# Per-head matmuls on halves of TensorE's columns, scores and values in one visit

## What was changed

**S and V per head.** Each pair's matmul becomes two, one per head, with 64 weight columns each. Head 0's result goes to partitions 0 to 63, head 1's to 64 to 127. In the built program these matmuls have a tile of 128 rows by 64 columns of the array, at column 0 or column 64; all others, the turn too, keep 128 by 128. S streams the same 96 keys for each head; V streams the 64 columns of its own head instead of 128. S and V are now 16 passes each. The halves alternate: pair 0 head 0, pair 0 head 1, pair 1 head 0, and so on.

**Order.** V of group i and S of group i+2 are now one stage, "VS". A run has g+2 visits with S or V and g with A, where it had 3g (g groups). `spread` thus has 14 stages where it had 18, and 10 where it had 12: in a run of 6 groups S0, S1, A0, VS0, A1 stand behind chunks 0, 2, 4, 6, 8.

**Banks.** V writes `ps_b` (256 columns), which A uses too; `ps_a` has scores alone. S waits only for the scores before it (`masked`), V no longer waits for `ps_a`, and A waits for the rest of the group before (`x_ready`).

**Reading.** As each head's result is on its own partitions, `round_x` and `rest_x` are one instruction of 128 partitions each instead of two of 64.

```diff
-    for i in range(groups - 2):
-        order += [("A", i), ("V", i), ("S", i + 2)]
-    return order + [("A", groups - 2), ("V", groups - 2), ("A", groups - 1), ("V", groups - 1)]
+    for i in range(groups):
+        order += [("A", i), ("VS" if i + 2 < groups else "V", i)]
+    return order
...
+            def scores(G, slot, batch, i12):
+                pe.wait_ge(qk_loaded[slot], loads_of(batch, i12, 32))
+                if not isinstance(G, int) or G >= 1:
+                    pe.wait_ge(masked, G)
+                for p in range(PAIRS):
+                    for hh in range(2):
+                        last = nc.tensor.matmul(ps_a[hh * QT:(hh + 1) * QT, p * KEYS:(p + 1) * KEYS],
+                                                q_T[:, slot, p * P + hh * QT:p * P + (hh + 1) * QT],
+                                                k_T[:, slot, p * KEYS:(p + 1) * KEYS], start=True, stop=True)
+                last.then_inc(scored, 1)
...
                 elif what == "A":
                     pe.wait_ge(probs_ready, G + 1)
-                    if alone and i >= 1:
+                    if not alone:
+                        pe.wait_ge(x_ready, G)
+                    elif i >= 1:
                         pe.wait_ge(probs_T_ready, G)
...
-                    if not alone:
-                        if i < groups - 1:
-                            pe.wait_ge(masked, G + 2)
-                        else:
-                            pe.wait_ge(x_ready, 2 * G)
                     for p in range(PAIRS):
-                        last = nc.tensor.matmul(mixed_ps[:, p * P:(p + 1) * P], v_win[:, slot, p * P:(p + 1) * P],
-                                                probs_T[:, p, :], start=True, stop=True)
+                        for hh in range(2):
+                            last = nc.tensor.matmul(mixed_ps[hh * D:(hh + 1) * D, p * QT:(p + 1) * QT],
+                                                    v_win[:, i12 % ATT_RING, p * P + hh * D:p * P + (hh + 1) * D],
+                                                    probs_T[:, p, hh * QT:(hh + 1) * QT], start=True, stop=True)
                     last.then_inc(mixed, 1)
+                    if what == "VS":
+                        scores(G + 2, (i12 + 2) % ATT_RING, batch, i12 + 2)
...
             def attention_step(slots, c, G0, par, edges):
                 what, i = slots.get(c, ("", 0))
-                if what == "S":
-                    centre(G0 + i, i, edges.get(i, 0))
-                elif what == "V":
+                if what in ("V", "VS"):
                     rest_x(G0 + i, i, par, False)
+                if what in ("S", "VS"):
+                    n = i if what == "S" else i + 2
+                    centre(G0 + n, n, edges.get(n, 0))
```

More of the change, by code:

```diff
@@ L197, in piece, with mixed_block @@
             return raw, w2_hi[:, t, :], w2_lo[:, t, :]
[L199 to L203, removed]
+        def mixed_block(i, alone):
+            src = ps_y[:, i, 0:PAIRS * QT] if alone else ps_b[:, 0:PAIRS * QT]
+            return src.rearrange("p (a b) -> p a b", a=PAIRS)
         def loads_of(batch, i12, each):
@@ L343, in _, with stage @@
         def _(pe):
-            def stage(what, i, groups, batch, i12, alone=False):
-                slot = i12 % ATT_RING
+            def scores(G, slot, batch, i12):
[8 more added lines that the diff above has]
+                last.then_inc(scored, 1)
+            def stage(what, i, batch, i12, alone=False):
                 G = batch * GPS + i12
-                mixed_ps = ps_y[:, i, :] if alone else ps_a[:]
+                mixed_ps = ps_y[:, i, :] if alone else ps_b[:]
                 if what == "S":
[L351 to L361, removed]
+                    scores(G, i12 % ATT_RING, batch, i12)
                 elif what == "A":
                     pe.wait_ge(probs_ready, G + 1)
-                    if alone and i >= 1:
+                    if not alone:
+                        pe.wait_ge(x_ready, G)
+                    elif i >= 1:
                         pe.wait_ge(probs_T_ready, G)
@@ L370, in stage @@
                     pe.wait_ge(probs_T_ready, G + 1)
-                    pe.wait_ge(v_loaded[slot], loads_of(batch, i12, 16))
-                    if not alone:
-                        if i < groups - 1:
-                            pe.wait_ge(masked, G + 2)
-                        else:
-                            pe.wait_ge(x_ready, 2 * G)
+                    pe.wait_ge(v_loaded[i12 % ATT_RING], loads_of(batch, i12, 16))
                     for p in range(PAIRS):
-                        last = nc.tensor.matmul(mixed_ps[:, p * P:(p + 1) * P], v_win[:, slot, p * P:(p + 1) * P],
-                                                probs_T[:, p, :], start=True, stop=True)
+                        for hh in range(2):
+                            last = nc.tensor.matmul(mixed_ps[hh * D:(hh + 1) * D, p * QT:(p + 1) * QT],
+                                                    v_win[:, i12 % ATT_RING, p * P + hh * D:p * P + (hh + 1) * D],
+                                                    probs_T[:, p, hh * QT:(hh + 1) * QT], start=True, stop=True)
                     last.then_inc(mixed, 1)
+                    if what == "VS":
+                        scores(G + 2, (i12 + 2) % ATT_RING, batch, i12 + 2)
             def first_product(mlp, idx, par, cols, c, t):
@@ L427, in mlp_run @@
                     if what:
-                        groups, batch, g0 = attention
+                        batch, g0 = attention
                     if kind == "first":
@@ L433, in mlp_run @@
                     if what:
-                        stage(what, i, groups, batch, g0 + i)
+                        stage(what, i, batch, g0 + i)
             pe.wait_ge(ident_ready, 1)
             for what, i in ALONE_TENSOR:
-                stage(what, i, FIRST_GPB, 0, i, alone=True)
+                stage(what, i, 0, i, alone=True)
             FEW, MANY = slice(0, FIRST_TOK), slice(0, TOK)
-            mlp_run(0, 0, 0, 2 * FIRST_GPB, FEW, FIRST_BUSY, (FIRST_GPB, 0, FIRST_GPB))
-            mlp_run(0, 1, 1, 4 * FIRST_GPB, FEW, FIRST_BUSY, (FIRST_GPB, 0, 2 * FIRST_GPB))
-            mlp_run(0, 2, 0, 6 * FIRST_GPB, FEW, BUSY, (GPB, 1, 0))
+            mlp_run(0, 0, 0, FIRST_GPB, FEW, FIRST_BUSY, (0, FIRST_GPB))
+            mlp_run(0, 1, 1, 2 * FIRST_GPB, FEW, FIRST_BUSY, (0, 2 * FIRST_GPB))
+            mlp_run(0, 2, 0, 3 * FIRST_GPB, FEW, BUSY, (1, 0))
             with pe.Fori(0, B - 2) as j:
[L445 to L448, removed]
+                mlp_run(0, 2 * j + FIRST_RUNS, 1, GPS * j + (GPS + GPB), MANY, BUSY, (j + 1, GPB))
+                mlp_run(0, 2 * j + FIRST_RUNS + 1, 0, GPS * j + 2 * GPS, MANY, BUSY, (j + 2, 0))
+            mlp_run(0, RUNS - 2, 1, B * GPS - GPB, MANY, BUSY, (B - 1, GPB))
+            mlp_run(0, RUNS - 1, 0, B * GPS, MANY)
             with pe.Fori(0, NB // 2 - 1) as j:
@@ L475, in round_x @@
                 act.wait_ge(mixed, G + 1)
-                for hh in range(2):
-                    rows, src = own_block(i, hh, alone)
-                    nc.scalar.copy(x_hi[rows, par, :, i * QT:(i + 1) * QT], src).then_inc(x_hi_ready, 1)
+                nc.scalar.copy(x_hi[:, par, :, i * QT:(i + 1) * QT], mixed_block(i, alone)).then_inc(x_hi_ready, 1)
             def bend(mlp, idx, width, t):
@@ L505, in attention_step @@
                     turned(G0 + i)
-                elif what == "V":
+                elif what in ("V", "VS"):
                     round_x(G0 + i, i, par, False)
                 what, i = slots.get(c - 1, ("", 0))
-                if what == "S":
-                    exponentiate(G0 + i, i)
+                if what in ("S", "VS"):
+                    n = i if what == "S" else i + 2
+                    exponentiate(G0 + n, n)
             def read_y(mlp, run, cols, stored):
@@ L601, in rest_x @@
             def rest_x(G, i, par, alone):
-                dve.wait_ge(x_hi_ready, 2 * G + 2)
+                dve.wait_ge(x_hi_ready, G + 1)
                 cols = slice(i * QT, (i + 1) * QT)
[L605 to L608, removed]
+                nc.vector.tensor_tensor(x_lo[:, par, :, cols], mixed_block(i, alone),
+                                        x_hi[:, par, :, cols].bitcast(F32), ALU.subtract).then_inc(x_ready, 1)
             def gate(mlp, idx, width, t):
@@ L633, in attention_step @@
                 what, i = slots.get(c, ("", 0))
-                if what == "S":
-                    centre(G0 + i, i, edges.get(i, 0))
-                elif what == "V":
+                if what in ("V", "VS"):
                     rest_x(G0 + i, i, par, False)
+                if what in ("S", "VS"):
+                    n = i if what == "S" else i + 2
+                    centre(G0 + n, n, edges.get(n, 0))
                 what, i = slots.get(c - 2, ("", 0))
-                if what == "S":
-                    normalise(G0 + i, i)
+                if what in ("S", "VS"):
```

(2 more changed lines are left out.)

## The program it belongs to

```python
for c in range(nc):                               # chunks of 32 queries; 16 keys left, 8 right, 8 memory keys
    scores = scale * np.matmul(q_c, k_full.transpose(0, 1, 3, 2))
    scores = scores - np.max(scores, axis=-1, keepdims=True)
    a = np.exp(scores)
    a = a / (np.sum(a, axis=-1, keepdims=True) + 1e-09)
    out[:, :, c_start:c_end] = np.matmul(a, v_full)
...
h = x @ w_in                                      # 3072x512 @ 512x2048
g = h * np.clip(h + 3.0, 0.0, 6.0) / 6.0
x = g @ w_out                                     # 2048x512
...
h = x @ w_in2
x = np.maximum(0.01 * h, h) @ w_out2
```

## Baseline

| | |
|---|---|
| median of 3 runs | 1222.18 us (1221.89 to 1222.77) |
| profiled execution | 1222.89 us, its span 1221.1 us |
| TensorE passes (PE) | 1196.6 us busy, 98% of the span, 7104 passes |
| TensorE weight loads (PEld) | 1139.6 us, 93% |
| VectorE (DVE), ScalarE (ACT), GpSimd (POOL) | 43%, 33%, 9% |
| granted TensorE clock | 1.000 |

### Its profile

The page is one execution under the profiler, slowest core; times in us unless marked ns, Lnnn a source line. Parts: engine busy times, 40 slices in busy tenths (PEclk is TensorE's granted clock), DMA queues, the critical chain, the costliest instruction groups (busy, mean ns, idle before and its releaser), DMA issues.

```text
span 1221.1 us, 18524 instructions
## 1 busy us (share of the span) xinstructions
PE 1196.6 (98%) x7104; PEld 1139.6 (93%) x7104; DVE 520.1 (43%) x1050; ACT 401.0 (33%) x828; POOL 113.2 (9%) x110
## 2 busy tenths in 40 slices
PE   5999999999999999999999999999999999999998
PEld 5999989999999999999999999999999999999997
DVE  6566465654445546544434433323232323223222
ACT  2454343333333333333332222222232223222222
POOL 5460000000000000000049700000000000000000
PEclk9999999999999999999999999999999999999999
DMA  7452221212212112121045301010010101010000
GB/s 211 123 158 84 60 79 49 80 43 70 62 32 85 44 45 90 44 70 51 1 129 148 104 1 53 1 52 0 1 51 0 52 0 52 0 52 1 27 1 26
DMA packets 53123, 68.07 MB, mean 56 GB/s; under 512 B 3904, under 2 KB 35136, under 8 KB 53056
## 3 DMA queue, kind: packets, MB, share of 16 engines
q1 hardware_dynamic: 53056, 67.12, 17.9%
HBM read 54.53 MB, written 12.58 MB: 55 GB/s over the span
## 4 chain that ended last, share of the span: by engine, by line
PE 91%; DVE 4%; DMA 2%; ACT 1%; issue 1%; POOL 1%; SPq 0%; ACTq 0%; DVEq 0%
PE ps_h L390 42%; PE ps_y L414 22%; PE ps_y L408 19%; PE ps_a L358 3%; PE ps_a L378 3%; PE ps_b L367 2%; DMA w_raw<-in_moe_w_out 1%; DVE probs L598 1%; POOL w_lo L340 1%; DVE g_lo L623 0%; DVE row_sum L592 0%; DVE probs L585 0%; DVE act_f L615 0%; DVE x_lo L607 0%; PE ps_y L378 0%
## 5 line engine op out<-in xcount | busy, mean ns | idle before, releaser
L390 PE MATMUL ps_h<-x_hi,w_hi 128*128 128x384 f32 (+1 forms) x1088 | 362.3, 333 | 2.7 <-DVE x_lo L607 1.8
L390 PE MATMUL ps_h<-x_hi,w_lo 128*128 128x384 f32 (+1 forms) x1088 | 356.0, 327 | 0.0
L390 PE MATMUL ps_h<-x_lo,w_hi 128*128 128x384 f32 (+1 forms) x1088 | 355.4, 327 | 0.0
L390 PEld LDWEIGHTS ps_h<-x_hi,w_hi 128*128 128x128 f32 x1088 | 205.9, 189 | 8.4 <-DVE x_lo L607 2.0
L390 PEld LDWEIGHTS ps_h<-x_lo,w_hi 128*128 128x128 f32 x1088 | 205.8, 189 | 4.8
L390 PEld LDWEIGHTS ps_h<-x_hi,w_lo 128*128 128x128 f32 x1088 | 205.4, 189 | 0.0
L623 DVE TENSOR_TENSOR g_lo<-act_f,g_hi 128x384 fp32r<-128x384 f32 (+1 forms) x272 | 159.3, 586 | 102.8 <-ACT g_hi L494 99.0
L618 DVE TENSOR_TENSOR act_f<-act_f,ps_h 128x384 f32<-128x384 f32 x128 | 70.8, 553 | 283.2 <-ACT act_f L488 283.2
L408 PE MATMUL ps_y<-g_hi,w_hi 128*128 128x384 f32 (+1 forms) x576 | 187.8, 326 | 0.2 <-DVE g_lo L623 0.2
L408 PE MATMUL ps_y<-g_lo,w_hi 128*128 128x384 f32 (+1 forms) x576 | 183.0, 318 | 0.0
L408 PE MATMUL ps_y<-g_hi,w_lo 128*128 128x384 f32 (+1 forms) x576 | 183.0, 318 | 0.0
(11 more groups left out here) (46 smaller groups left out, 880.4 us busy)
## 6 DMA issues: line engine op xcount, KB each, us to landing
q_T<-in_q_t SPq DMA_DIRECT2D x48, 256.0 KB, 2.9
k_T<-in_k_t SPq DMA_DIRECT2D x48, 192.0 KB, 3.2
v_win<-in_v_w SPq DMA_DIRECT2D x48, 192.0 KB, 2.5
w_raw<-in_moe_w_in SPq DMA_DIRECT2D x32, 256.0 KB, 3.0
w_raw<-in_moe_w_out SPq DMA_DIRECT2D x32, 256.0 KB, 2.8
q_T<-x SPq DMA_DIRECT2D x8, 768.0 KB, 5.9
out<-y_out SPq DMA_DIRECT2D x7, 768.0 KB, 4.0
x<-y_out SPq DMA_DIRECT2D x12, 384.0 KB, 3.4
```

The costliest lines, as they stand in the source:

```text
L390: last = nc.tensor.matmul(ps_h[:, t % H_BANKS, 0:cols.stop - cols.start], w, x[:, par, kt, cols], start=(n == 0), stop=(n == 3 * KT - 1))
```

## A guess before measuring

TensorE was taken to bound the kernel. Visits -7, waits that go -7 and the part where attention is alone -3 summed to -17 against 1222.9: 1205 us, range 1193 to 1250.

## Timing with the edit

Run time went down by 1.5%.

The changed kernel takes **1203.68 us** (median of 4 runs, 1203.05 to 1205.31) against 1222.47 for the kernel before on the same chip: 0.9847 of its time, 95% interval 0.9832 to 0.9861. The forecast was 1205. The profiled execution's span went from 1221.1 to 1202.1 us, 19.0 less.

The account below looks back on a forecast made before the run.

Parts of the forecast that it names:

- The bound: Whole kernel: TensorE's passes fill 98% of the span, so a microsecond of its time is a microsecond of the kernel.
- Halves side by side: S and V visits: the two halves' passes and loads overlap wholly, 0.68 us for S, 0.46 for V; chance 0.50.
- The rival of loads one after the other: S and V: passes overlap but weights load one at a time, 0.90 us each; 1232 us in all, chance 0.27.
- First pair 0.07 and switch 0.3: Visits behind chunks: 0.07 us for a first pass without partner, 0.3 for changing width both ways; visits' term -7.
- 0.09 of today's visit: Full-width S or V visit: 0.09 of its 0.90 us is lost on leaving; taken as the switch's low end.
- Waits that go, -7: TensorE's waits of A0 for `normalise` and, in the third run, of S for `rest_x` mostly vanish: -7 us.
- Alone part, -3: Where attention runs alone: single casts and subtraction save 1.6 us, shorter V visits another 1.6; term -3.
- Waits added, 0: A now waits for the rest of the group before, but that is hidden: zero; 0.6 us per late A otherwise.

Follow-up runs that it names:

- the order alone: Kernel before with the new order and banks but full-width S and V and two reads per group: 1215.16 us, ratio 0.9956.
- the halves alone: Kernel before with column halves and single reads, keeping its old order, banks and waits: 1217.52 us, ratio 0.997.

## Review

### Why the prediction was right

- **The bound.** TensorE was and is the bound; each term could be counted in its time. The total came out at -19 against -17, with terms missed on both sides: the first S and one V visit (-1) against issue and first-run waits (+1.8).
- **Halves side by side (0.68 and 0.46 a visit).** Right, and for loads as well as passes: pairs of S are 0.08 apart, pairs of V 0.06. The rival of loads one after the other would have shown VS visits of 1.8; they have 1.28 from first pass to follower. Here the Trainium skill's sentence that tiles load and multiply in parallel ("TensorEngine Tiling (Array Packing)", Key Properties) agrees with the trace.
- **First pair 0.07 and switch 0.3.** Together 0.37 were assumed. The trace has 1.02 - 0.66 = 0.36 for S and 0.82 - 0.46 = 0.36 for V. The term came out at -8 against -7. That the size is so close is luck: 0.3 was the middle of 0.09 and 0.49, taken because nothing spoke for either end, and the ends would have made the term -19 or +5. What the trace has in its place is a wait of about 0.1 on either side, after which the first load is bare. One step in it was misread, though: 0.09 of today's visit was put down to leaving and is part of the eight loads. In this sum that made no difference, as 0.90 a visit was the measured whole; it did mislead the expectation for the order alone.
- **Waits that go, -7.** Measured -7.7. A0's margin is 0.7 instead of 0.4, and in the third run 0.4 of its wait stays instead of 0.7. What I gave to the banks in the third run comes with the halves and single reads too, as the halves alone show.
- **Alone part, -3.** -4.0 between the two traces, 2.9 against the trace of the order alone, so the runs don't tell it from the forecast. The last two V save 0.95 each instead of 0.8, and S, for which I had counted nothing, is shorter as well (its records together last 1.55 instead of 1.86 to 2.0).
- **Waits added, 0.** A never waits for `rest_x`. Two small ones came instead that I had not named: the first run now overtakes GpSimd's weight work, 0.6 to 1.9 us in the three executions profiled, and 0.5 to 1.1 more of issue, in which no engine is waited for.

### What to carry to other kernels

A matmul whose weights are half zeros, or whose result is half unused, can be cut into column halves that run side by side, but each change of width costs about a third of a microsecond a visit here, so it pays only if the narrow work stands together: alone the halves brought 3.4 us, and the whole change, with V and S joined, 17 to 19. Price a visit from the pass before to the pass after, and ask first whether it is bound by loads or by streaming: full-width visits that were bound by loads gained nothing from standing together. A new order is worth reading for the waits it moves apart, which were 7.7 of the 19 us here and went without any halves too.

### What was not expected of the hardware

- A half's passes overtake up to three waiting passes of the other half: eight in a row on one half cost about 25 us, not 49, and four in a row 3.5.
- A change between 128 and 64 columns is waited for about 0.1 us after the last column, less than the 0.165 that a record (its end modelled) still lasts, and then the first load is bare (0.11 or 0.06); one tiny full-width matmul inside a visit costs 0.49 us.
- Issue time between loop bodies differs from one execution to the next (0.6 to 1.9 us with the same or nearly the same program). Why was not tried.
